# A chunked recurrence with two mixture layers: unread products in TensorE's waits of the first and last octet, and y's parts at other places in the last four

## The edit

A helper `keep_busy` multiplies the constant tile `ones` by itself into a PSUM bank, where nothing reads the product. 22 such products are issued before the first octet, 10 in the last octet, and 3 behind it. Before the first octet, the decays are transposed back to rows ahead of r and v. In the last four octets (`LATE`), TensorE computes y's last part of the octet before (`y_solved`) behind the first product of this one, the state part behind the second rough round, and the part from `kt` behind the third product of the solver; VectorE's `output` of the octet before stands between two steps of the solver. As the decays of two octets are then needed longer, they get a third buffer (`wt_third`), used by every third octet.

```diff
@@ -109,6 +109,7 @@
     JOBS = 9
     UPDATES = OCT - B
+    LATE = range(OCT - B, OCT)
 
     x_dram = nc.dram_tensor("x_dram", (DM, N), F32, kind="Internal").ap()
@@ -228,6 +229,7 @@
         mb = chunk_sb("mb", [P, B, PAIRS, P])
         yt = chunk_sb("yt", [P, 2, PAIRS, P])
+        wt_third = chunk_sb("wt_third", [P, PAIRS, P + 1])
         chunks.close()
         tok = sb("tok", [P, NT, DM])
@@ -278,6 +280,10 @@
         py = up[:, 2, :]
         pz = misc[:, :]
+
+        def decays(o):
+
+            return wt[0:PR, o % 3] if o % 3 < 2 else wt_third[0:PR]
 
         def slots(tile, p):
@@ -666,7 +672,7 @@
             def end_decay(g, bb):
 
-                last = wt[0:PR, bb % 2, :, P:P + 1].broadcast_to([PR, PAIRS, 2 * D])
+                last = decays(g * B + bb)[:, :, P:P + 1].broadcast_to([PR, PAIRS, 2 * D])
                 mine = own[0:PR].rearrange("p q (o d) -> p o (q d)", o=1).broadcast_to([PR, PAIRS, 2 * D])
                 nc.gpsimd.tensor_tensor(wend[0:PR, bb % 2].rearrange("p i q d -> p i (q d)"), mine, last,
@@ -711,7 +717,7 @@
 
             pool.wait_ge(c_w_in[0], 16)
-            full_decay(3, 0, 0)
+            full_decay(1, 0, 0)
             scaled_a(0, 0)
             scaled_b_k(0, 0)
@@ -1034,9 +1040,9 @@
                                          .broadcast_to([P, PAIRS, 2, width]), ACT.Copy, scale=0.0).then_inc(c_zero, 1)
             first = Jobs()
+            previous(first, 0, 0)
             channels(first, r_t[:, 0])
             channels(first, v_t)
-            previous(first, 0, 0)
             channels(first, a_t, pw)
             channels(first, b_t)
@@ -1077,6 +1083,11 @@
                 return pt[:, slot, :]
 
+            def keep_busy(bank, count):
+
+                for _ in range(count):
+                    nc.tensor.matmul(bank[:, 0:P], ones[:], ones[:], start=True, stop=True, skip_group_check=True)
+
             def w_by_channels(g, bb):
                 pe.wait_ge(c_w_in[bb % 2], fills(g, bb) * 16)
@@ -1088,7 +1099,7 @@
                 bank = job_bank(tj)
                 for p in range(PAIRS):
-                    ins = nc.tensor.transpose(bank[:, p * P:p * P + PR], wt[0:PR, bb % 2, p, 0:P], ident[0:PR, 0:PR])
+                    ins = nc.tensor.transpose(bank[:, p * P:p * P + PR], decays(g * B + bb)[:, p, 0:P], ident[0:PR, 0:PR])
                 ins.then_inc(c_tj, 1)
 
@@ -1152,6 +1163,11 @@
                                      start=(p == 0), stop=False, skip_group_check=True)
 
+            def y_solved(o):
+
+                pe.wait_ge(c_rsm, 2 * o + 2)
+                y_by_head(bt[:, o % 2], rs_t, last=True).then_inc(c_yj, 1)
+
             def value_query(tj, buf):
                 slot, before = tj.take()
@@ -1204,9 +1220,12 @@
                 pe.wait_ge(c_akm, 2 * o + 2)
                 by_head(pz, ak_t, vp[:, buf], first=empty, last=True).then_inc(c_x, 1)
-                wait(pe, c_ya, o)
-                if not empty:
-                    y_state(buf, bb)
+                if o in LATE:
+                    y_solved(o - 1)
+                else:
+                    wait(pe, c_ya, o)
+                    if not empty:
+                        y_state(buf, bb)
                 pe.wait_ge(c_nb, 2 * o + 2)
                 pe.wait_ge(c_xc, 2 * o + 1)
@@ -1214,12 +1233,20 @@
                     pe.wait_ge(c_rv[1 - buf], fills(*following) * 3 * 16)
                     slots_by_channels(tj, vp[:, 1 - buf])
+                else:
+                    keep_busy(pw, 2)
                 pe.wait_ge(c_za, o * ROUNDS + 1)
                 rough_by_head(pz, n_b, z_b).then_inc(c_zj, 1)
                 pe.wait_ge(c_rvm, 2 * o + 2)
-                y_by_head(kt[:, buf], rv_t, first=empty)
+                if o in LATE:
+                    pe.wait_ge(c_ya, o)
+                    y_state(buf, bb)
+                else:
+                    y_by_head(kt[:, buf], rv_t, first=empty)
                 pe.wait_ge(c_za, o * ROUNDS + 2)
                 by_head(pz, n_t, zz, first=True, last=True).then_inc(c_zj, 1)
+                if o in LATE:
+                    y_by_head(kt[:, buf], rv_t)
                 if not last:
                     for p in range(PAIRS):
@@ -1232,9 +1259,13 @@
                     a_by_channels(tj, *following)
                     a_done = tj.now()
+                else:
+                    keep_busy(pw, 2)
                 pe.wait_ge(c_za, o * ROUNDS + 4)
                 slots_by_channels(tj, zf)
                 sa_done = tj.now()
+                if not following:
+                    keep_busy(pw, 2)
                 if not last:
                     for p in range(PAIRS):
@@ -1260,8 +1291,10 @@
                     dots(both(ak_banks), k_t, a_t, c_ak)
                     value_query(tj, 1 - buf)
-                pe.wait_ge(c_rsm, 2 * o + 2)
-                y_by_head(bt[:, buf], rs_t, last=True).then_inc(c_yj, 1)
+                else:
+                    keep_busy(pw, 4)
+                if o + 1 not in LATE:
+                    y_solved(o)
 
             tj = Jobs()
@@ -1269,15 +1302,20 @@
                     octet(tj, g, bb, (g, bb + 1) if bb + 1 < B else None if last else (g + 1, 0), last)
 
+            pe.wait_ge(s_sel, 1)
+            keep_busy(pz, 7)
             pe.wait_ge(c_const, 1)
             w_by_channels(0, 0)
+            keep_busy(pz, 4)
+            w_by_tokens(tj, 0, 0)
             pe.wait_ge(c_const, 2)
             pe.wait_ge(c_fill, 1)
...
             by_channels(tj, rp[:, 0])
             slots_by_channels(tj, vp[:, 0])
-            w_by_tokens(tj, 0, 0)
+            keep_busy(pz, 5)
             a_by_channels(tj, 0, 0)
+            keep_busy(pz, 6)
             pe.wait_ge(c_fill, 3)
             b_by_channels(tj, 0, 0)
@@ -1293,6 +1331,7 @@
 
 
+            keep_busy(pw, 3)
             pe.wait_ge(c_ta, jobs_before(OCT - 1) + 1)
             pe.wait_ge(c_ya, OCT)
@@ -1543,7 +1582,7 @@
                 dve.wait_ge(c_w, g * B + bb + 1)
                 for p in range(PAIRS):
-                    ins = nc.vector.tensor_tensor_scan(wt[0:PR, bb % 2, p, 1:P + 1], pw[0:PR, p * P:(p + 1) * P],
+                    ins = nc.vector.tensor_tensor_scan(decays(g * B + bb)[:, p, 1:P + 1], pw[0:PR, p * P:(p + 1) * P],
                                                        ones[0:PR, :], 1.0, ALU.mult, ALU.mult)
                 ins.then_inc(c_scan, 1)
@@ -1628,7 +1667,7 @@
                 z_new = filled(zf)
                 if following:
-                    wait(dve, c_ya, o)
+                    wait(dve, c_ya, o - (o in LATE))
                     scan(*following)
                 else:
@@ -1636,6 +1675,8 @@
                 dve.wait_ge(c_zj, o * ROUNDS + 1)
                 nc.vector.tensor_tensor(z_b[:], x_pairs, zps_first, ALU.subtract).then_inc(c_za, 1)
+                if o in LATE:
+                    output((o - 1) // B, (o - 1) % B)
                 dve.wait_ge(c_zj, o * ROUNDS + 2)
                 nc.vector.tensor_tensor(filled(zz), x_pairs, zps, ALU.subtract).then_inc(c_za, 1)
@@ -1676,7 +1717,8 @@
                     dve.wait_ge(c_nm, 2 * o + 4)
                     norm(*following, dd)
-                    output(g, bb)
+                    if o + 1 not in LATE:
+                        output(g, bb)
                 else:
                     x_lo(0, 0, 1)
@@ -1688,7 +1730,7 @@
                 wait(dve, c_yout[buf], (g * (B // 2) + bb // 2) * 2 * 16)
                 nc.vector.tensor_tensor(yt[0:PR, buf], py[0:PR].rearrange("p (i t) -> p i t", i=PAIRS),
-                                        wt[0:PR, buf, :, 0:P], ALU.mult).then_inc(c_ya, 1)
+                                        decays(o)[:, :, 0:P], ALU.mult).then_inc(c_ya, 1)
 
             def chunk(g, dd, last=False):
@@ -1698,6 +1740,7 @@
             nc.vector.memset(wp[:, :, :, D:HP], 1.0)
             nc.vector.memset(wt[:, :, :, 0:1], 1.0)
+            nc.vector.memset(wt_third[:, :, 0:1], 1.0)
             step = P // QUARTERS
             count, row, first, own_count = (n_t[:, i, 0, 0:n] for i, n in enumerate((P, step, 1, 1)))
```

## The program it belongs to

```python
# batch 4, heads 8, seq 768, head_dim 40
for t in range(S):
    y[:, :, t] = np.einsum('bhd,bhde->bhe', rt, state)
    Sa = np.einsum('bhde,bhe->bhd', state, at)
    state_decay = state * wt[:, :, None, :] - np.einsum('bhd,bhe->bhde', Sa, bt)
    state = state_decay + np.einsum('bhd,bhe->bhde', vt, kt)
# x = y as (3072, 320); 8 experts of 320 -> 1024 -> 320
for e in range(E):
    h = np.maximum(x @ w1[e], 0.0)
    out += P[:, e:e + 1] * (h @ w2[e])     # P: softmax-like gate, normalised 8 times by rows and columns
# then 320 -> 2048 -> 320 with g = h if h > 0 else exp(h) - 1
```

## Where the time went without the edit

| | |
|---|---|
| median of 3 runs | 2166.04 us (2165.13 to 2166.51) |
| the profiled execution's own time, and its span | 2166.12 us, 2164.0 us |
| PE busy | 2134.7 us (99%) |
| PEld busy | 1929.6 us (89%) |
| DVE busy | 1353.4 us (63%) |
| ACT busy | 804.4 us (37%) |
| POOL busy | 410.1 us (19%) |
| chain that ended last, by engine | PE 96%, ACT 2%, DVE 1% |
| PE busy from 10 to 15 us | 2.16 us |
| PE busy from 440 to 460 us, granted clock | 14.77 us, 0.74 |

### One profiled run, no edit

How to read it: one execution, slowest core, us unless ns; L and a number is a source line. 1 busy time by engine, 2 the same in 40 slices (tenths; PEclk the granted TensorE clock), 3 DMA queues, 4 the chain that set the end, 5 groups by cost and what they waited for, 6 DMA issues and landing times.

```text
span 2164.0 us, 35770 instructions
## 1 busy us (share of the span) xinstructions
PE 2134.7 (99%) x14644; PEld 1929.6 (89%) x14644; DVE 1353.4 (63%) x2429; ACT 804.4 (37%) x1419; POOL 410.1 (19%) x376
## 2 busy tenths in 40 slices
PE   7999999999999999999999999999999999999999
PEld 7899999878888998999999899999999999999998
DVE  6888888754457655555555555555555566666665
ACT  3433333333224333333333333343343333433333
POOL 4533333301233111011111111111021110110100
PEclk9999999999999999999999999999999999999999
DMA  6333434331100000000000000000000000011001
GB/s 104 66 65 66 65 65 65 62 91 36 47 30 18 27 1 28 27 1 27 27 1 27 28 1 27 28 1 27 28 1 28 21 8 28 1 28 27 1 21 53
DMA packets 193780, 70.49 MB, mean 33 GB/s; under 512 B 153424, under 2 KB 189776, under 8 KB 193616
## 3 DMA queue, kind: packets, MB, share of 16 engines
q1 hardware_dynamic: 193616, 68.19, 14.3%
HBM read 60.31 MB, written 7.86 MB: 32 GB/s over the span
## 4 chain that ended last, share of the span: by engine, by line
PE 96%; ACT 2%; DVE 1%; issue 0%; POOL 0%; DMA 0%; SPq 0%; ACTq 0%; POOLq 0%; DVEq 0%
PE up L1403 19%; PE up L1362 12%; PE yps L1460 9%; PE yps L1461 9%; PE yps L1462 9%; PE up L1410 7%; PE misc L1170 4%; PE yps L1379 4%; PE yps L1377 4%; PE yps L1378 4%; PE yps L1129 3%; PE up L1144 2%; PE up L1102 2%; PE up L1129 1%; PE misc L1163 1%; PE up L1152 1%
## 5 line engine op out<-in xcount | busy, mean ns | idle before, releaser
L1917 DVE SCALAR_TENSOR_TENSOR tok<-yps,prob,tok 128x320 f32<-128x320 f32 x672 | 343.1, 547 | 134.7 <-PE yps L1462 134.6
L1460 PE MATMUL yps<-w2h,hh 128*128 128x320 f32 x1344 | 415.0, 309 | 0.6 <-DVE hl L1900 0.4
L1462 PE MATMUL yps<-w2h,hl 128*128 128x320 f32 x1344 | 415.0, 309 | 0.0
L1461 PE MATMUL yps<-w2l,hh 128*128 128x320 f32 x1344 | 415.0, 309 | 0.0
L892 ACT ACTIVATE up<-up 128x512 f32<-128x512 f32 x252 | 146.7, 582 | 396.8 <-PE up L1403 395.1
L1460 PEld LDWEIGHTS yps<-w2h,hh 128*128 128x128 f32 x1344 | 252.3, 188 | 22.4 <-DVE hl L1900 1.4
L1461 PEld LDWEIGHTS yps<-w2l,hh 128*128 128x128 f32 x1344 | 252.3, 188 | 10.4
L1462 PEld LDWEIGHTS yps<-w2h,hl 128*128 128x128 f32 x1344 | 252.4, 188 | 0.0
L696 POOL TENSOR_TENSOR w1l<-w1l_raw,w1h 128x768 fp32r<-128x768 f32 x68 | 103.3, 1519 | 610.9 <-ACT w1h L801 610.9
L1900 DVE SCALAR_TENSOR_TENSOR hl<-up,hh 128x512 fp32r<-128x512 f32 x168 | 115.6, 688 | 161.1 <-ACT hh L904 161.0
L1900 DVE SCALAR_TENSOR_TENSOR hl<-hl_raw,hh 128x512 fp32r<-128x512 f32 x168 | 117.0, 697 | 147.1 <-ACT hh L904 147.1
(11 more groups left out here) (231 smaller groups left out, 4177.4 us busy)
## 6 DMA issues: line engine op xcount, KB each, us to landing
w2l_raw<-in_moe_w SPq DMA_DIRECT2D x16, 640.0 KB, 5.7
w1l_raw<-in_moe_w SPq DMA_DIRECT2D x32, 256.0 KB, 3.1
xr_raw<-x_dram SPq DMA_DIRECT2D x12, 512.0 KB, 4.0
w1l_raw<-in_moe_w SPq DMA_DIRECT2D x32, 128.0 KB, 3.6
wp<-in_w SPq DMA_DIRECT2D x24, 160.0 KB, 3.2
rp<-in_r SPq DMA_DIRECT2D x24, 160.0 KB, 3.1
vp<-in_v SPq DMA_DIRECT2D x48, 80.0 KB, 3.2
raw<-in_a SPq DMA_DIRECT2D x24, 160.0 KB, 3.7
```

The lines of the kernel that those rows point to most:

```text
L1460: nc.tensor.matmul(o, hh[:, tile, c], wh, start=first, stop=False)
L1461: nc.tensor.matmul(o, hh[:, tile, c], wl, start=False, stop=False)
L1462: ins = nc.tensor.matmul(o, hl[:, tile, c], wh, start=False, stop=last)
L1917: nc.vector.scalar_tensor_tensor(out=acc, in0=yps[:, s, 0:DM], scalar=prob_of(blk * NSUB + s, e), in1=acc, op0=ALU.mult, op1=ALU.add).then ...
```

## Forecast, written ahead of the run

The prediction took TensorE to bound both ends of the recurrence. Its terms, -4.0 - 1.7 + 0.5 (start), -0.5 (late octets) and -3.5 (end), sum to -9.2 us, so 2156.8 us; range 2153.0 to 2162.5 us.

## Measured

The kernel needs nearly the same time, 0.43% less.

The changed kernel takes 2156.59 us (median of 6 runs, 2156.41 to 2157.03) against 2166.18 us for the kernel before in the same rounds: ratio 0.9957, 95% interval 0.9945 to 0.997. That is 9.6 us less.

What follows compares the result with a forecast made beforehand.

Steps and rivals of the forecast that it cites:

- The slow start costs 4.0 us: First octet, scores' start to end of L1170: 9.8 us, about 5.8 us at the late pace; gain 4.0 us.
- Full speed near 12 us: Start: added products from 1 us on make an unbroken run from about 6.6 us, bringing full speed near 12 us.
- Moving the decays: Start: decay transposes move from 8.29 us to the scan's end, 6.57 us, and all that follows hangs on them: -1.7 us.
- Each added product 0.22 us, their overrun 0.5 us: Start: eleven products before a's and b's transposes last 0.22 us each at the slow pace and overrun their waits: +0.5 us.
- Late octets 0.5 us: Late octets: reordering y's parts, the state part and the kt part nets -0.5 us over four octets.
- The boundary between two octets: Late octets: taking y's last part (1.09 us) from the octet's end gains only 0.5 us, as L1170 waits for VectorE's mask.
- The state part waits for the output: Late octets: the state part waits for the output, which sits between two solver steps: +0.35 us.
- Filling the 1.1 us wait: Late octets: moving the kt part fills the 1.1 us wait before L1180.
- The clock would hold at the end, 3.5 us: End: clock at 0.50 from 450 to 458 us costs 3.5 us; with waits about half filled it holds: -3.5 us.
- The moved kt part would help to hold the clock: End: the added products and the moved kt part fill about half of the waits, so the clock is expected to hold.
- The strongest case on the other side: Both ends: clock neither rises sooner nor holds; 2.4 us overrun and 1.4 us output waits outweigh 1.7 us; about 2168 us.

## Review

### Why the prediction was right

The main cause of the 9.6 us is TensorE's clock at both ends of the recurrence. Without the 22 unread products before the first octet the changed kernel takes 2161.48 us instead of 2156.59 (4.9 us), and without the 13 in and behind the last octet 2159.66 us (3.1 us). Transposing the decays first is worth 1.6 us (2158.18 us with them back behind r and v). The late order of y's parts is worth nothing (2156.52 us without it). The four differences sum to 9.5 us of the 9.6. Parts taken back one at a time need not add up, but here the traces split the gain in the same way: TensorE is 6.4 us ahead when the second octet begins (4.9 and 1.6 by the runs), and the last octet with the first expert matmuls adds 3.0 us (3.1 by the run).

The forecast was 9.2 us and 2156.8 us; the measured time is 2156.59 us. This closeness is partly luck, as these terms show.

- **The slow start costs 4.0 us between the start of the scores and the end of the first vp,ak_t products: right.** The stretch took 9.8 us before and 5.9 us after (13.32 to 19.18 us). To read the speed from the lengths and not from the page's clock row was the step that mattered: that row shows 1.00 for the whole start in both kernels, while the same scores last 2.08 us in one and 1.16 us in the other.
- **Full speed near 12 us: wrong, it came at about 5.3 us.** The forecast counted only the run of work from 6.6 us on. The products that start at 0.99 us last 3.36 us and join the decays' first transposes and the next products, and that was enough. So the transposes ran fast as well, and the scores came 2.48 us sooner (15.80 to 13.32 us). Moving the decays (8.29 to 6.65 us) explains 1.6 us of this, for which the forecast had 1.7 us; the other 0.8 us it did not have. The reason given for the rise was weak too: that an unbroken run of matmuls had brought the speed back within 4 us at the first expert matmuls. Before the change TensorE worked without a recorded wait from 13.93 to 25.6 us, and its scores up to 21.22 us were slow throughout. That the rise came in time was partly luck.
- **Each added product 0.22 us, their overrun 0.5 us: both wrong.** An f32 product of 128x128 is two matmul records, so 3.50 us for "x16" was eight products, 0.44 us each. The added ones last 0.48 us at the slow pace (3.36 / 7) and 0.25 us at the fast one (1.28 / 5, 1.50 / 6). At the fast pace they overrun by only 0.1 us: `bt` is complete at 11.87 us (start 11.00, length 0.87) and its transposes start at 11.97 us. With the first eleven removed, five of the later ones run at the slow pace in front of a's transposes (2.34 us instead of 1.28), and the kernel takes 1.4 us more. In all, the start gave 6.4 us and not the 5.2 us forecast.
- **Late octets 0.5 us: wrong, nothing.** The lead grew by 0.3 us up to the last octet and was lost again in it. Each part of the mechanism is in the trace. The boundary between two octets gained: from the r,v scores to the next vp,ak_t products 1.84 us (411.46 to 413.30) against 2.49 us (417.91 to 420.40), where the ak_t mask then ends the wait. The state part waits for the output, 0.30 us each time. What the forecast left out is that y's last part (16 records, eight products) now stands between the vp,ak_t products and the solver's first round in place of the shorter state part: 3.01 us (413.30 to 416.31) against 2.68 us (420.40 to 423.08). Filling the 1.1 us wait gained little, as the solver's own chain through VectorE ends it: 3.06 us from the third-round products to the next round, against 3.16.
- **The clock would hold at the end, 3.5 us: right in kind, 3.1 us in size.** The clock's price was well read: the y product behind the last scores lasts 1.09 instead of 1.98 us, the scores 1.16 instead of 2.08 us, and the first expert matmuls give 1.83 us (a lead of 7.89 us grows to 9.72 us). The forecast did not count that the late order lengthens the last octet: from its first products to the first expert matmul it takes 15.66 us (431.29 to 446.95), and 15.20 us without the late order (431.58 to 446.78).
- **The moved kt part would help to hold the clock: not needed and not sufficient.** With the late order and no products at the end, the clock was at 0.50 from 444 us; with the products and no late order, it stayed at 1.00.

The strongest case on the other side, put at 2168 us, was that the clock would neither rise sooner nor hold. It did not occur. Its price used the 0.22 us per product as well, and so was too low. The run without the later eleven products before the first octet shows how near it lay for the start: the clock rose, fell again before the scores, and 4.0 of the 4.9 us were lost.

The Trainium skill, on its page "TensorE: Matmul & The Clock Gate", section "What's actually happening", says that the array runs at 1.2 GHz by default and at 2.4 GHz after being busy for a while, so that the first matmuls of a kernel are slow. The traces agree, by a factor of 1.8 on the scores (2.08 / 1.16). The same page, section "HAM oscillation — how this bites in real kernels", puts the fall in the kernel it describes down to single idle gaps longer than any seen here. Here the clock fell after shorter ones: behind waits of 1.11, 0.58 and 0.69 us in the last octet before the change, and behind waits of 2.00 and 0.89 us at the start with only the first eleven products. So in these runs several short waits in a row were enough.

### What to carry to other kernels

When TensorE has waits in a stretch before or behind one that it fills, compare the length of one and the same instruction in both. Here a factor of 1.8 was the clock. Unread products in TensorE's waits won it back where they stood right ahead of the work that must be fast, and they were cheap where they ended about when that work's inputs came (0.1 us late here). Raising the clock early was of little use where waits followed: eleven products at the start alone kept 0.9 of 4.9 us, eleven just before the scores 3.5. Which of the 13 at the end are needed was not tried.

Moving real work into a wait gained nothing here, as another engine's chain ended that wait and the place that the work left was filled by other work on the path.

### What the runs showed of the hardware that was not expected

- The granted clock of the profile reads 1.00 at the start of the span while the matmuls are at the slow pace (scores of 2.08 us at 15.80 us before). After a recorded fall it reads 0.63 and 0.50 for the same slow scores, in the run with only the first eleven products. So in these profiles a reading of 1.00 ahead of the first recorded change does not tell the level.
- In that run 5.4 us of scores without a wait (operands of 40 partitions, 13.55 to 18.98 us) did not bring the speed back, nor did they before the change (15.80 to 21.22 us). It came back in both during or right behind the transposes and products with operands of 128 partitions that follow. With products of `ones` at 128 partitions from 0.99 us on, it was up at 5.3 us and, in another run, by 4.5 us. Whether the partitions are the reason was not tried.
